# Two 64-row low passes of the first layer as two row tiles of TensorE

### What is the reference?

```python
def _moe_ref(x, w_in, w_out):
    h = x @ w_in
    g = h - np.tanh(h)
    return (g @ w_out).astype(np.float32)

def _moe2_ref(x, w_in, w_out, a, b):
    h = x @ w_in
    h2 = h * h
    h3 = h2 * h
    P = a[0] + a[1] * h + a[2] * h2 + a[3] * h3
    Q = 1.0 + np.abs(b[0]) * np.abs(h) + np.abs(b[1]) * h2
    g = P / (Q + 1e-06)
    return (g @ w_out).astype(np.float32)

def reference(**kwargs):
    ...
    attn_out = _attn_ref(**attn_kwargs)     # 7 softmaxed taps per head over the sequence
    x = attn_out.reshape(8192, 192)
    x = _moe_ref(x=x, **moe_kwargs)         # w_in 192 x 2048, w_out 2048 x 192
    return _moe2_ref(x=x, **moe2_kwargs)    # the same sizes
```

### What does the change do?

Two first-layer chunks are now worked as a pair: four matmuls for the first chunk, four for the second, and then the two last ones, each with 64 rows, the first on partitions 0 to 63 and the second on 64 to 127. For the second, a DMA copies the high part of the 64 left-over input rows to the upper partitions of a new tile; the 128-row form also multiplied the low part of these weights with the rest of the input on the upper partitions, and this product of two low parts is now left out. The waits and left-over products that stood between the two chunks of a pair stand between their groups of four; the left-over product of the second chunk comes after the pair. The scratch tile `mid_rest` moves into a slot of `quad` to make room. The second layer keeps the old form.

```diff
-        mid_rest = sb("mid_rest", [P, TB])
+        in_tail_low_rows = sb("in_tail_low_rows", [P, TB], F32R)
...
+        mid_rest = quad[:, 0, :]
...
+            def copy_tail(blk):
+                sp.wait_ge(split1_hi, 2 * blk + 2)
+                sp.dma_start(in_tail_low_rows[D1:P, :].bitcast(F32), in_tail[0][0:D1, :].bitcast(F32)).then_inc(in1_copied, 16)
...
+            copy_tail(0)
...
+                if known(n, 0, NB - 1):
+                    copy_tail(n + 1)
...
+            def up_pair(c, banks, before_second, before_tiles):
+
+                own = [slice(i * P, (i + 1) * P) for i in (c, c + 1)]
+                for i, (f, h) in enumerate(zip(own, banks)):
+                    if i == 1:
+                        before_second()
+                    nc.tensor.matmul(h, up_hi[0][:, f], in_hi[0][:, :], start=True, stop=False)
+                    nc.tensor.matmul(h, up_hi[0][:, f], in_lo[0][:, :], start=False, stop=False)
+                    nc.tensor.matmul(h, up_lo[0][:, f], in_hi[0][:, :], start=False, stop=False)
+                    nc.tensor.matmul(h, up_tail_hi[0][:, f], in_tail[0][:, :], start=False, stop=False)
+                before_tiles()
+                nc.tensor.matmul(banks[0], up_tail_lo[0][0:D1, own[0]], in_tail[0][0:D1, :], start=False,
+                                 stop=True).then_inc(hid1_ready, 1)
+                nc.tensor.matmul(banks[1], up_tail_lo[0][D1:P, own[1]], in_tail_low_rows[D1:P, :], start=False,
+                                 stop=True).then_inc(hid1_ready, 1)
...
+                    def first_bank_wait(cc):
+                        if cc < 4:
+                            s, count = first_half_bank_free(n, half, cc)
+                            wait(pe, s, count)
+                        else:
+                            pe.wait_ge(g1_ready, n * NC + half * HALF + cc - 3)
+
+                    def left_product(cc):
+                        if has2(left) and not last(n) and cc < LAG2:
+                            down2_chunk(left, left_c - LAG2 + cc)
+
+                    def between(cc):
+                        if cc != 1:
+                            left_product(cc)
+                        first_bank_wait(cc + 1)
+
+                    def copy_wait(cc):
+                        if half == 0 and cc == 0:
+                            pe.wait_ge(in1_copied, (n + 1) * 16)
+
                     for cc in range(HALF):
-                        if has1(n):
+                        if has1(n) and cc % 2 == 0:
                             if half == 0 and cc == 0:
                                 pe.wait_ge(in1_ready, n + 1)
-                            if cc < 4:
-                                s, count = first_half_bank_free(n, half, cc)
-                                wait(pe, s, count)
-                            else:
-                                pe.wait_ge(g1_ready, n * NC + half * HALF + cc - 3)
+                            first_bank_wait(cc)
...
-                            up(0, half * HALF + cc, hid[:, cc % 4, :], hid1_ready)
-                        if has2(left) and not last(n) and cc < LAG2:
-                            down2_chunk(left, left_c - LAG2 + cc)
+                            up_pair(half * HALF + cc, (hid[:, cc % 4, :], hid[:, cc % 4 + 1, :]),
+                                    partial(between, cc), partial(copy_wait, cc))
+                        if cc == 1 or not has1(n):
+                            left_product(cc)
```

More of the change, by code:

```diff
@@ L1 @@
 from contextlib import ExitStack
+from functools import partial
 import concourse.bass as bass
@@ L108, in taps_mlp_mlp_kernel @@
         share_done, share_ready = sem("share_done"), sem("share_ready")
-        turned, split1_hi, in1_ready = map(sem, ("turned", "split1_hi", "in1_ready"))
+        turned, split1_hi, in1_ready, in1_copied = map(sem, ("turned", "split1_hi", "in1_ready", "in1_copied"))
         split2_hi, mid_split, in2_ready = map(sem, ("split2_hi", "mid_split", "in2_ready"))
```

### What did one profiled run look like?

One profiled execution on the slowest core, in us unless ns is written; L12 is line 12 of the kernel. 1 busy time (PEld: TensorE's weight loads), 2 busy tenths in 40 slices (PEclk: granted clock), 3 DMA queues, 4 the chain that ended last, 5 costly groups with the idle time before them and its releaser, 6 DMA issues.

```text
span 1371.4 us, 20533 instructions
## 1 busy us (share of the span) xinstructions
PE 1294.2 (94%) x6016; PEld 1055.2 (77%) x6016; DVE 1146.9 (84%) x1749; ACT 1211.0 (88%) x1954; POOL 986.4 (72%) x717
## 2 busy tenths in 40 slices
PE   0999999999999999999999999999999999999977
PEld 0778778778878778778778878778788778887865
DVE  6978888788897878888788898878888787888798
ACT  2478999989899898999989899898999989899987
POOL 6598687777868678687777868677687767845532
PEclk9999999999999999999999999999999999999999
DMA  8300000010000000000010000000000010000000
GB/s 201 110 1 33 1 15 31 11 32 11 32 0 11 32 11 32 5 19 19 11 32 11 32 0 11 32 11 32 11 30 2 11 32 12 1 1 12 1 12 12
DMA packets 12256, 31.57 MB, mean 23 GB/s; under 512 B 1220, under 2 KB 7490, under 8 KB 11712
## 3 DMA queue, kind: packets, MB, share of 16 engines
q1 hardware_dynamic: 11936, 31.19, 7.4%
q10 hardware_dynamic: 288, 0.00, 0.0%
HBM read 24.89 MB, written 6.29 MB: 23 GB/s over the span
## 4 chain that ended last, share of the span: by engine, by line
DVE 31%; issue 26%; POOL 20%; PE 10%; ACT 10%; DMA 1%; POOLq 1%; DVEq 0%; ACTq 0%; SPq 0%
POOL g_lo L261 7%; DVE hid L560 7%; DVE work L553 6%; POOL prod L179 5%; DVE work L566 5%; POOL mix_sum L167 5%; DVE work L633 5%; PE acc L436 4%; DVE work L629 4%; POOL work L276 2%; ACT L343 2%; ACT g L338 1%; DMA work<-in_moe_w_in 1%; ACT g_hi L306 1%; ACT work L366 1%
## 5 line engine op out<-in xcount | busy, mean ns | idle before, releaser
L276 POOL TENSOR_TENSOR work<-work 128x512 f32<-128x512 f32 x256 | 331.0, 1293 | 206.9 <-ACT work L366 204.1
L261 POOL TENSOR_TENSOR g_lo<-g,g_hi 128x512 fp32r<-128x512 f32 x256 | 332.8, 1317 | 154.5 <-ACT g_hi L306 152.5
L436 PE MATMUL acc<-down,work 128*128 128x192 f32 x2048 | 391.1, 334 | 30.0 <-DVE work L566 27.9
L436 PEld LDWEIGHTS acc<-down,work 128*128 128x128 f32 x2048 | 334.3, 190 | 93.0 <-DVE work L566 76.3
L409 PE MATMUL hid<-in_hi,up_hi 128*128 128x512 f32 x512 | 240.9, 470 | 16.6 <-DVE in_tail L504 5.9
L595 DVE TENSOR_TENSOR g<-hid,g 128x512 f32<-128x512 f32 x256 | 171.3, 687 | 95.5 <-ACT g L338 94.5
L629 DVE TENSOR_TENSOR work<-work,hid 128x512 f32<-128x512 f32 x256 | 175.2, 684 | 69.5 <-ACT work L362 69.5
L306 ACT CAST g_hi<-g 128x512 fp32r<-128x512 f32 x256 | 157.6, 615 | 73.5 <-DVE g L595 73.5
L366 ACT ACTIVATE work<-work,slope 128x512 f32<-128x512 f32 x256 | 207.8, 812 | 0.0
L411 PE MATMUL hid<-in_hi,up_lo 128*128 128x512 f32 x512 | 204.2, 399 | 0.0
L410 PE MATMUL hid<-in_lo,up_hi 128*128 128x512 f32 x512 | 204.0, 398 | 0.0
(11 more groups left out here) (70 smaller groups left out, 1898.9 us busy)
## 6 DMA issues: line engine op xcount, KB each, us to landing
x_rows<-in_x SPq DMA_DIRECT2D x14, 960.0 KB
out<-res SPq DMA_DIRECT2D x16, 384.0 KB, 2.3
work<-in_moe_w_in SPq DMA_DIRECT2D x2, 1024.0 KB, 9.8
work<-in_moe_w_in SPq DMA_DIRECT2D x4, 512.0 KB, 12.7
taps<-in_weight_gen SPq DMA_DIRECT2D x16, 112.0 KB, 2.0
work<-in_moe_w_out SPq DMA_DIRECT2D x1, 1536.0 KB, 23.9
down<-in_moe_w_out SPq DMA_DIRECT2D x1, 1536.0 KB, 9.6
x_rows<-in_x SPq DMA_DIRECT2D x1, 768.0 KB
```

The costliest lines, as they stand in the source:

```text
L261: nc.gpsimd.tensor_tensor(g1_lo[:, cc, :], g1[:, cc % G_SLOTS, :], g1_hi[:, cc, :].bitcast(F32), ALU.subtract).then_inc(lo1_ready, 1)
L276: nc.gpsimd.tensor_tensor(quad[:, jj % W_SLOTS, :], quad[:, jj % W_SLOTS, :], lin[:, jj % A_SLOTS, :], ALU.mult).then_inc(q_ready, 1)
L436: mm = nc.tensor.matmul(acc2[:, t // 2, t % 2 * D:(t % 2 + 1) * D], acts[:, t * P:(t + 1) * P], down2[:, c, :], start=(c == 0 and t % 2 == ...
```

### What were the times without the change?

| | |
|---|---|
| time, median of 3 (lowest to highest) | 1373.6 us (1373.46 to 1374.17) |
| the profiled execution's own time / its span | 1373.2 us / 1371.4 us |
| granted TensorE clock (share of full speed) | 0.997 |
| TensorE matmuls busy | 1294.2 us, 94% |
| ScalarE busy | 1211.0 us, 88% |
| VectorE busy | 1146.9 us, 84% |
| GpSimd busy | 986.4 us, 72% |
| fifth matmul of the up-projections (L413), 512 of them | 203.5 us, 397 ns each |
| chain that ended last, by engine | VectorE 31%, issue 26%, GpSimd 20%, TensorE 10%, ScalarE 10% |

### What was expected?

It took as the bound when the in-order, nearly full ScalarE gets its work: 1.4 us in one half plus 0.4 in the other, 1.8 us a block, some 14 blocks, +25 us, so 1398 us, range 1376 to 1415.

### Did it help?

New time over old: 1.0356, so slower.

The changed kernel takes 1422.2 us (1421.59 to 1423.15, four runs) against 1373.53 us for the one before on the same chip: 1.0356 times as long, with a 95% interval of 1.0343 to 1.0368, or 48.7 us more.

The account below looks back on a forecast made before the run.

Parts of the forecast that it names:

- term for half B: First-layer stretch without the middle split: ScalarE's 1.2 us more idle time takes in most of the delay; about 0.4 us stay.
- that for half A: First-layer stretch with the middle split: ScalarE is nearly without idle time up to the second layer; some 1.4 us stay.
- the count of blocks: Whole kernel: the loss of 1.8 us a block was taken for some 14 blocks, +25 us.
- The main cause: First layer: the tanh of a pair's first chunk also waits for the second chunk; ScalarE works in order; +25 us.
- The delay itself: Pair of chunks 2 and 3: the tanh of chunk 2 starts at some 578.1 instead of 576.37, 1.7 us later.
- The 30 us that the overlap was to save at most: First layer on TensorE: one matmul slot of about 0.234 us saved per pair, 128 pairs; not expected to arrive.
- The rival: First layer: ScalarE takes up the later tanh in idle time, two thirds of 30 us arrive: 1353 us; faster: 0.14.
- The saving of the first pair: First pair of a half: its saving vanishes in the wait for VectorE that ended at 573.14.
- The copy of the rows: Copy of the left-over input rows: has a long lead and costs nothing on the path.

### Why was the prediction right in its sign and wrong in its size?

The prediction was 1398 us, 25 us more than before, with a range of 1376 to 1415. Measured were 1422.2 us, 48.7 more. A block's first layer runs in two stretches of eight chunks, or four pairs. In one of them, half A, ScalarE also splits the middle activations and copies a result; the other is half B. The prediction followed the tanh of one held-back chunk in each half and let too little of its delay stay. The sum (14 blocks of 1.8 us, 25.2 us) fell 23.5 us short: 11.9 by its term for half B (15 blocks of 0.79 us), 8.7 by that for half A (15 of 0.58 us) and 1.8 by the count of blocks.

- **The main cause is the one it named**: the tanh of a pair's first chunk has to wait for the second chunk, and ScalarE, which works in order, cannot make that up before the second layer. With the changed order but two ordinary 128-row matmuls at the end of a pair the kernel took 1417.2 us against 1373.4, so the order alone costs 43.8 us. In another kernel the row tiles were kept, but from the second pair of a half on they end the first chunk and begin the second, so that the first does not wait for the second. It took 1381.5 us. Both kernels keep the copy of the rows and the moved scratch tile.
- **The delay itself was forecast as 1.7 us and was 2.02 us.** The prediction let the tiles of chunks 2 and 3 start some 6.7 us after the second layer's last exponential, 0.23 us sooner than the old last matmul of chunk 3, and the tanh 0.4 us after the tiles. The tiles started after 6.82 us, as the step into them takes 0.32 us instead of 0.23, and the tanh 0.60 us after them.
- **Half A was mis-sized**: "some 1.4 us stay", and 1.98 us stayed. The prediction itself said that ScalarE has next to no idle time there, and gave no reason for the 0.3 us that it let go. From the tanh of chunk 2 to the second layer ScalarE took 9.76 us before and 9.72 after, so it makes nothing up. A kernel that holds back the first two pairs of a half and not the later two also loses 1.98 us in this half, so the later pairs do not add to it.
- **Half B is where the sum failed most**: 0.4 us was expected, 1.19 us came. The prediction followed only the pair of chunks 2 and 3. For this pair it was right that ScalarE takes the delay in: with the first two pairs alone held back (and row tiles throughout) this half lost 0.03 us. But the pairs of chunks 4 and 5 and of 6 and 7 are held back as well, and that costs the rest, 1.16 us. No run tells these two pairs apart. In the trace after, the tanh of chunk 6 starts 12.33 us after the last exponential of the second layer (647.04 - 634.71), where before it was 10.92 us (622.38 - 611.46). Of these 1.41 us only 0.22 are worked off before the second layer.
- **The 30 us that the overlap was to save at most were priced too high, and this did not matter for the sign**, since the sum did not count on them. The steps into and out of the tiles had no term. The two tiles do run side by side, but entering and leaving the 64-row form costs more than the overlap saves: a pair lasts 2.50 us instead of 2.34. Had the last matmul really been saved, it would have lasted 2.34 - 0.23 = 2.11 us. The rival, 1353 us with TensorE setting the pace, had no such saving to live on: with nothing held back from the second pair on, the kernel was still 8.1 us slower than before. With a single 64-row matmul in each chunk of the old order, which has no partner to pay for the steps, the kernel took 1417.7 us, 44.3 us more, and a chunk 1.55 us instead of 1.17.
- **What it took to be free was free or nearly so.** The saving of the first pair was indeed not seen: the next product still waits for VectorE, now for 0.44 us instead of 0.63, and starts 2.15 us after the last exponential against 2.17. The copy of the rows lands after 2.2 us, and in the whole trace TensorE waited for it for 2.0 us, in one place.
- **The count of blocks** was 14 in the prediction; 15 times the 3.17 us of one block give 47.6 us.

The holding back and the steps do not add up: 43.8 us for the first alone and 8.1 us for the tiles without most of it, against 48.7 us together. In half A the slower pairs after the held-back chunk cost nothing more: from the tanh of chunk 2 to the second layer ScalarE takes 9.72 us with the row tiles and 9.72 us with 128-row matmuls in their place.

### What carries over to other kernels?

When two pieces of work are joined so that they finish together, look at who takes the first one: an engine that works in order and has no idle time left loses the whole wait, here 2 us in half A, and where it has some, follow every pair and not only the first (half B lost 0.03 us by the first two pairs and 1.16 by the later two). If tiles are to share the array, place them so that the first consumer is not held back (at the end of one piece and the beginning of the next: 1381.5 instead of 1422.2 us). And before one pair of small matmuls is put among full ones, price the way in and out of it: here 0.32 us into it, 0.42 out of it and 0.34 after the first full matmul behind it, against 0.23 us between full ones. That is 0.39 us more, for one matmul of 0.23 us that the pair saves.

### What was not expected of the hardware?

- A 64-row matmul of 512 columns alone among 128-row ones is dearer than a full one: 0.38 us more a chunk. Whether one or two of them run between, the next full matmul starts 0.42 us after they do.
- In half A the table load of the tanh now comes, in 12 of the 14 such stretches that start behind a second layer, only after the wait for the first pair, and ScalarE is idle for 1.21 us before it. In half B it comes at once, 0.62 us after the start of the last exponential (why the two halves differ is not shown):
```profile
592.23 0.60 ACT L401 ACTIVATE hid<-work 128x512 f32<-128x512 f32 x1
...
594.04 1.28 ACT L348 ACT_TABLE_LOAD   x1 [1.21 <-PE hid L438]
...
634.71 0.60 ACT L401 ACTIVATE hid<-work 128x512 f32<-128x512 f32 x1
...
635.33 1.28 ACT L348 ACT_TABLE_LOAD   x1
```
  This 1.2 us does not reach the end. The kernel with the tiles in the middle of the pair has it too (its first tanh of half A starts 3.12 us after the last exponential, 1.91 before), and its half A is only 0.16 us longer, because VectorE is busy with the second layer's last chunks until then: it takes the first difference 4.08 us after the last exponential, 4.09 before.
